# Block sums of v: a reduction on VectorE from a feature-major copy of v, in place of selector products on TensorE, for head pairs 3 to 7

## The edit

For pairs 3 to 7 the twelve products `vs` and the product `vp` go. A second copy of v by feature (128 features of the pair x 768 tokens, 384 KB a pair) is loaded into one buffer `vT`; VectorE sums each 32 tokens in slot 3p-2 and copies the 24 sums to a second place beside them, TensorE turns them with one transpose `vt` in the slot where `vp` was, and ScalarE's copy out of the bank scales by 1/32. Pairs 0 to 2 stay as they were.

```diff
+    FIRST_VT = 3
...
-             ("ks", [128, 2, NB], fp32)],
+             ("ks", [128, 2, NB], fp32), ("vT", [128, S], fp32), ("vT_sums", [128, 2, KA], fp32)],
...
             at = GP * p - 1 if p >= 2 else 3 * p
-            fills_at[at].append(("vs", p))
-            fills_at[at + 1].append(("vp", p))
+            if p < FIRST_VT:
+                fills_at[at].append(("vs", p))
+            fills_at[at + 1].append(("vp" if p < FIRST_VT else "vt", p))
...
                 load_v(p)
+                if p >= FIRST_VT:
+                    if p > FIRST_VT:
+                        sp.wait_ge(vT_reduced, p - FIRST_VT)
+                    sp.wait_ge(q_in[p % NQB], 16 * (p // NQB + 1))
+                    sp.dma_start(vT[:, :], vT_in[p]).then_inc(vT_in_done, 16)
                 if 2 <= p < 2 + KC:
...
-                    a.activation(vsum[0:KA, p % 2, :], src[0:KA, 0:2 * D], ACT.Copy).then_inc(vsum_ready, 1)
+                    a.activation(vsum[0:KA, p % 2, :], src[0:KA, 0:2 * D], ACT.Copy,
+                                 scale=1.0 if u[0] == "vp" else 1.0 / BLOCK).then_inc(vsum_ready, 1)
...
+            for i in range(2):
+                vv.memset(vT_sums[:, i, NB:KW], 0.0).then_inc(vT_set, 1)
...
+            def value_sums(p):
+                if p >= FIRST_VT + 2:
+                    dve.wait_ge(vsum_ready, p - 1)
+                dve.wait_ge(vT_in_done, 16 * (p - FIRST_VT + 1))
+                vv.tensor_reduce(out=vT_sums[:, p % 2, 0:NB], in_=vT[:, :].rearrange("p (n s) -> p n s", s=BLOCK),
+                                 op=ALU.add, axis=AX.X).then_inc(vT_reduced, 1)
+                dve.wait_ge(vT_reduced, p - FIRST_VT + 1)
+                if p < FIRST_VT + 2:
+                    dve.wait_ge(vT_set, 2)
+                vv.tensor_copy(vT_sums[:, p % 2, KW:KA], vT_sums[:, p % 2, 0:NB]).then_inc(vT_summed, 1)
...
                 if i % GP == 2 and i // GP + 1 < NP:
                     key_maxima(i // GP + 1)
+                if i % GP == 1 and FIRST_VT <= i // GP + 1 < NP:
+                    value_sums(i // GP + 1)
...
+                elif what == "vt":
+                    pe.wait_ge(vT_summed, u[1] - FIRST_VT + 1)
+                    pe.wait_ge(vT_set, 2)
...
+                elif what == "vt":
+                    ins = t_.transpose(bk[0:KA, 0:2 * D], vT_sums[:, u[1] % 2, :], ident[:, :])
```

More of the change, by code:

```diff
@@ L20, with attention_mixer_program @@
 BLOCK, WINDOW, TQ = 32, 16, 64
-def attention_mixer_program(nc, qT_in, kT_in, vw_in, w_in, wsT_in, b_spatial, woT_in, w_in2, cw_in2, w_out2,
+def attention_mixer_program(nc, qT_in, kT_in, vw_in, vT_in, w_in, wsT_in, b_spatial, woT_in, w_in2, cw_in2, w_out2,
                             out):
@@ L85, in overlay @@
             return found
-        vw, vs_s, vsum, ks, A_raw, wo2r0, A_l, wo2l0 = overlay(
+        vw, vs_s, vsum, ks, vT, vT_sums, A_raw, wo2r0, A_l, wo2l0 = overlay(
             "space_w",
             [("vw", [KA, NVB, NT, 2 * D], fp32), ("vs_s", [128, 2, 2 * D], fp32), ("vsum", [128, 2, 2 * D], fp32),
-             ("ks", [128, 2, NB], fp32)],
+             ("ks", [128, 2, NB], fp32), ("vT", [128, S], fp32), ("vT_sums", [128, 2, KA], fp32)],
             [("A_raw", [128, 7, 2, 512], fp32), ("wo2r0", [128, 2 * DM], fp32)],
@@ L201, in attention_mixer_program @@
             sem("psel_ready"), sem("eps_ready"))
+        vT_in_done, vT_set, vT_reduced, vT_summed = sem("vT_in"), sem("vT_set"), sem("vT_reduced"), sem("vT_summed")
         floor_ready, vw_clear = sem("floor_ready"), sem("vw_clear")
@@ L254, in bank_no @@
             if n < ATT:
-                return 2 if seq[n][0] in ("vs", "vp") else sum(u[0] not in ("vs", "vp") for u in seq[:n]) % 2
+                return 2 if seq[n][0] in ("vs", "vp", "vt") else sum(u[0] not in ("vs", "vp", "vt") for u in seq[:n]) % 2
             return (2 + n - ATT) % 8
@@ L265, in a_block @@
             return {(0, 0): A11, (1, 0): A12, (1, 1): A22}.get((f // 2, n))
-        empties = {"vs": vs_ready, "vp": vsum_ready, "v": v_relu, "u": u_ready, "s": biased}
+        empties = {"vs": vs_ready, "vp": vsum_ready, "vt": vsum_ready, "v": v_relu, "u": u_ready, "s": biased}
         count, freed, before_it = {}, [], []
@@ L576, in take @@
                     a.activation(vs_s[:, u[1] % 2, :], src[:, 0:2 * D], ACT.Copy).then_inc(vs_ready, 1)
-                elif u[0] == "vp":
+                elif u[0] in ("vp", "vt"):
                     p = u[1]
@@ L1351, in _laid_out @@
     conv = moe2_conv_w.reshape(moe2_conv_w.shape[0], -1, 128).transpose(2, 0, 1).reshape(128, -1)
-    return {"q": by_feature(q), "k": by_feature(k), "vw": v_win, "w_in": moe_w_in,
+    return {"q": by_feature(q), "k": by_feature(k), "vw": v_win, "vT": by_feature(v), "w_in": moe_w_in,
             "wsT": moe_w_spatial.T, "b": moe_b_spatial, "woT": two_rows(moe_w_out.T), "w2": moe2_w_in, "conv": conv,
```

## The program it belongs to

```python
def _attn_ref(q, k, v):                       # q, k, v: (2, 8, 768, 64)
    block, window = (32, 16)
    nb = S // block                           # 24 blocks
    k_sum = k.reshape(B, H, nb, block, D).max(axis=3)
    v_sum = v.reshape(B, H, nb, block, D).mean(axis=3)
    mask_l = np.abs(pos[:, None] - pos[None, :]) < window
    scores_s = scale * np.einsum('bhsd,bhnd->bhsn', q, k_sum) + np.log(block)
    scores_all = np.concatenate([np.where(mask_l, scores_l, -1e9), scores_s], axis=-1)
    a = softmax(scores_all)
    return np.matmul(a, np.concatenate([v, v_sum], axis=2))
# then moe (x @ w_in, relu, norm, spatial product, gate, w_out) on 2 x 768 x 512,
# then moe2 (x @ w_in2, relu, convolution over 3 tokens, sigmoid gate, w_out2)
```

## Baseline

| | |
|---|---|
| median of 3 runs | 337.78 us (336.8 to 339.44) |
| profiled execution, own time | 336.84 us |
| its span | 335.1 us |
| TensorE busy | 325.6 us (97%) |
| VectorE busy | 221.7 us (66%) |
| ScalarE busy | 167.1 us (50%) |
| GpSimd busy | 125.9 us (38%) |
| granted TensorE clock | 0.999 of full speed |
| DMA, bytes over the whole span | 24.72 MB, mean 74 GB/s |

### Its profile

One profiled execution on the slowest core, in us unless ns is written; L12 is line 12 of the kernel. 1 busy time (PEld: TensorE's weight loads), 2 busy tenths in 40 slices (PEclk: granted clock), 3 DMA queues, 4 the chain that ended last, 5 costly groups with the idle time before them and its releaser, 6 DMA issues.

```text
span 335.1 us, 7117 instructions
## 1 busy us (share of the span) xinstructions
PE 325.6 (97%) x2838; PEld 292.6 (87%) x2838; DVE 221.7 (66%) x517; ACT 167.1 (50%) x411; POOL 125.9 (38%) x131
## 2 busy tenths in 40 slices
PE   6898999999999999999999999999999999999995
PEld 6787888889998899889999998989898989999884
DVE  5687886352139980354576786898987677857662
ACT  3687888565233232445601714667736355536532
POOL 7567897756539999302995000000000000000000
PEclk9999999999999999999999999999999999999999
DMA  7778777100303300263000000000000003100005
GB/s 250 222 240 258 241 253 272 42 2 3 127 0 111 94 0 2 69 243 128 0 0 3 0 0 1 2 0 2 0 0 2 0 0 127 63 0 3 1 0 189
DMA packets 9025, 24.72 MB, mean 74 GB/s; under 512 B 1184, under 2 KB 1184, under 8 KB 8992
## 3 DMA queue, kind: packets, MB, share of 16 engines
q1 hardware_dynamic: 8992, 24.26, 22.0%
HBM read 21.11 MB, written 3.15 MB: 72 GB/s over the span
## 4 chain that ended last, share of the span: by engine, by line
PE 88%; DMA 7%; DVE 2%; SPq 1%; issue 0%; DVEq 0%
PE bank L1130 26%; PE bank L1132 26%; PE bank L1131 26%; DMA vw<-in_vw 4%; PE bank L1121 3%; PE bank L1108 3%; PE bank L1088 2%; DMA kT<-in_k 2%; PE bank L1180 1%; DMA qT<-in_q 1%; PE bank L1098 1%; PE bank L1183 1%; DMA out<-obuf_most 1%; SPq L378 0%; DVE obuf_most L955 0%; DVE hbuf L970 0%
## 5 line engine op out<-in xcount | busy, mean ns | idle before, releaser
L610 ACT ACTIVATE P<-P,nmax 128x120 f32<-128x120 f32 x96 | 36.7, 384 | 14.5 <-DVE nmax L846 14.4
L1131 PE MATMUL bank<-wo2l,hg_h 128*128 128x512 f32 x96 | 37.7, 392 | 0.0
L979 DVE SCALAR_TENSOR_TENSOR cbuf<-hbuf,cw,cbuf 128x768 f32<-128x768 f32 x32 | 32.3, 1013 | 6.6 <-ACT cbuf L699 6.4
L1130 PE MATMUL bank<-B_h,A_h 128*128 128x384 f32 x104 | 35.2, 338 | 0.7 <-DVE a L970 0.7
L1132 PE MATMUL bank<-B_h,A_l 128*128 128x384 f32 x104 | 35.0, 336 | 0.0
L1132 PE MATMUL bank<-wsT_h,vn_l 128*128 128x384 f32 x96 | 32.1, 334 | 0.0
L1130 PE MATMUL bank<-wsT_h,vn_h 128*128 128x384 f32 x96 | 32.1, 334 | 0.0
L1131 PE MATMUL bank<-wsT_l,vn_h 128*128 128x384 f32 x96 | 32.1, 334 | 0.0
L527 POOL TENSOR_TENSOR P<-P,rinv 128x480 f32<-128x480 f32 x24 | 23.6, 987 | 17.7 <-DVE rinv L834 17.2
L846 DVE CUSTOM_DVE_ANT_0 P<-bank,mask 128x120 f32<-128x120 f32 x96 | 21.3, 278 | 8.4 <-PE bank L1098 7.9
L553 POOL TENSOR_TENSOR A_l<-A_raw,A_h 128x1024 fp32r<-128x1024 f32 x7 | 18.1, 2629 | 19.5 <-DVE A_raw L886 19.5
(11 more groups left out here) (145 smaller groups left out, 883.8 us busy)
## 6 DMA issues: line engine op xcount, KB each, us to landing
vw<-in_vw SPq DMA_DIRECT2D x16, 288.0 KB, 4.2
kT<-in_k SPq DMA_DIRECT2D x8, 384.0 KB, 5.4
qT<-in_q SPq DMA_DIRECT2D x8, 384.0 KB, 3.6
stage<-in_wsT SPq DMA_DIRECT2D x6, 384.0 KB, 2.9
out<-obuf_most SPq DMA_DIRECT2D x9, 256.0 KB, 2.3
stage<-in_w SPq DMA_DIRECT2D x4, 512.0 KB, 3.5
wo2r<-in_wo SPq DMA_DIRECT2D x4, 512.0 KB, 5.1
wi_most<-in_w_in SPq DMA_DIRECT2D x3, 512.0 KB, 5.2
```

The lines of the kernel that those rows point to most:

```text
L610: a.activation(P[:, i % NP_, j, :], P[:, i % NP_, j, :], ACT.Exp, bias=nmax[:, c:c + 1], scale=-1.0, accum_out=rsum[:, c, 0:1]).then_inc(e ...
L979: vv.scalar_tensor_tensor(out=c, in0=h[:, t:t + S], scalar=cw[:, t * GC + gc:t * GC + gc + 1], in1=c, op0=ALU.mult, op1=ALU.add).then_inc( ...
L1130: t_.matmul(dst, lhs[0](c), rhs[0](c), start=first, stop=False, skip_group_check=more)
L1131: t_.matmul(dst, lhs[0](c), rhs[1](c), start=False, stop=False, skip_group_check=more)
```

## Forecast, written ahead of the run

From 27.8 us on the chain through attention was taken as TensorE back to back, before that loads. Terms -2.0 (fewer products), +3.9 (load of pair 3), +0.7 (bytes) gave +2.6 on 337.8: 340.4 us, range 336.5 to 343.3.

## Measured

The kernel now needs 2.2% more time.

The changed kernel takes 344.25 us (median of 6 runs, 343.14 to 347.06) where the kernel before takes 337.29 us (median of 6 runs beside them; the 337.78 us named earlier were its first three). Some executions of a kernel fall into a slower state, so every ratio in this document compares fast runs alone. The ratio is 1.0216, with a 95% interval of 1.0176 to 1.0256: it is slower by 7 us. The profiled execution took 344.34 us with a span of 342.6 us, 7.5 us more than the span before.

The account below looks back on a forecast made before the run.

Parts of the forecast that it names:

- The direction: Whole kernel: slower, +2.6 us on 337.8; chances 0.38 slower by over 1%, 0.55 within 1%, 0.07 faster by over 1%.
- the main mechanism: Slot 7: VectorE asks for vT(3) at 24.0 us, before its load lands, and stands; the larger term, about +3.9 us.
- the 2.0 us credited for TensorE's freed time: Pairs 3 to 7: five groups of selector products go, at most 4.0 us; half credited, -2.0 us.
- The wait for the load: Slot 7: vT(3) lands at 28.5 us, VectorE stands 4.5 us and sums for 1.0; about +3.9 us.
- The maxima of slot 9: On VectorE, behind the stand and sum: they would start near 34.6 us instead of 30.65, about +3.9 us.
- the landing: Load queue: vT(3) issued after v(3), which leaves at 22.84 us; vT(3) put at 28.5 us.
- VectorE's slack: Attention loop: a period of 8.2 us leaves VectorE about 1.6 us against some 1.0 us of added work a pair.
- The bytes, +0.7 us: Pairs 3 to 5: loads take 8.3 to 9.1 us a pair against the period of 8.2; +0.7 us.
- The forecast's 2.24 MB for a pair: Pairs 3 to 5 each load 2.24 MB with their piece of w_in, at 271 and 246 GB/s: 8.3 to 9.1 us.

## Afterwards

### Why the prediction was wrong

The forecast was 340.4 us with a range to 343.3; the kernel takes 344.25 us. It was a sum: 2.0 us won because TensorE has fewer products, 3.9 us lost because VectorE must wait for the load of pair 3, and 0.7 us lost by the added bytes. The direction and the main mechanism held. Two steps failed: the clock that falls behind a stand was left out (about 2.2 us), and the 2.0 us credited for TensorE's freed time did not come (0 measured). The load also landed 0.9 us later than put.

**The main cause.** VectorE is asked for the sum of pair 3 in slot 7, before its load is there. It stands for 4.80 us, TensorE stands for 4.95 us behind it, and TensorE's clock falls to half for some 10 us. With the change made for pair 3 alone, one load and one sum, the kernel took 345.28 us (ratio 1.0212, the full change 1.0216). With all five sums two slots later and not a byte less it took 337.96 us (1.0016). With the first sum alone put later, VectorE stood 5.82 us for the next pair instead, and the kernel took 344.85 us; with the change begun at pair 4, it stood 5.99 us for pair 4 and took 342.89 us. So it is the first early sum that costs, whichever pair it belongs to.

**The wait for the load: VectorE's own stand was nearly right, its cost at slot 9 was not.** The forecast had `vT` landing at 28.5 us and VectorE standing 4.5 us; it landed at 29.4 us and the stand was 4.80 us. The forecast let `vT` leave right behind `vw`, at 22.84 us. In the trace SyncE needed 1.90 us to issue `vw`, and then waited for the landing of q, behind which the code puts `vT`, so it left at 25.55 us. The later issue is not all of it: with 14 idle products put into TensorE's stand, `vT` left at 24.05 us and the sum still had to wait until 28.84 us. The maxima of slot 9, put at 34.6 us, 3.9 us behind the kernel before, started at 37.38 us, 6.73 us behind it. Of the difference, 0.9 us are the landing, about 1.4 us the low clock up to there (slots 7 to 9 took 6.25 us, and 4.84 us in the kernel with sums but no loads), and 0.6 us were lost before the sum had a part in it. With `vT` issued ahead of `vw` and without the wait for q the kernel took 341.68 us.

**The clock was left out.** The forecast read a stand as lost time alone. In the trace the granted clock was 0.50 from 30 to 38 us. From the maxima of slot 7 to those of slot 10 the changed kernel took 41.27 - 31.13 = 10.14 us; with the sums but without loads it took 35.27 - 27.31 = 7.96 us at full clock. About 2.2 us are thus the clock's, though a wait of 0.26 us for `vT` in slot 10 is in them. A kernel with 44 idle transposes behind the stand had every load and was back at full clock by 36 us: it took 5.42 us from slot 8 to slot 10, where the changed kernel took 7.82 us. Its loads had more time, but the changed kernel waits only those 0.26 us for one here, so the low clock is what holds this stretch up. Whether a clock held up through the stand would save these 2.2 us for the whole kernel was tried with idle work inside the stand. With 14 products slot 10 began 1.8 us sooner, but TensorE then stood 1.88 us in slot 16 for a reason that no view names, and the kernel took 344.36 us. This stays open.

**The credit of 2.0 us for TensorE's freed time was nothing.** With sums and transposes but no loads the kernel took 337.29 us (0.9996, 0.9975 to 1.0017): twelve selector products fewer for each of five pairs, and no gain. The forecast counted on VectorE's slack, 1.6 us per period, to take up a sum of 1.1 us well enough to leave half of the 4.0 us. The slack is not where the sum stands. The chain of the changed kernel shows the way of the delay in slot 16 (start us, us, what):

```profile
56.91 0.96 DVE vT_sums L822
57.90 0.18 DVE vT_sums L827
58.08 0.33 DVE x_l L846
...
58.62 0.28 DVE P L870
...
59.63 0.94 ACT P L619 x5
60.57 0.27 ACT x_h L607
60.84 0.49 ACT pT L614
61.33 0.14 issue
61.47 0.62 PE bank L1132 x4
```

The sum comes ahead of the maxima, ScalarE's exponentials wait for the maxima, ScalarE's copy of the probabilities (`pT`) stands behind the exponentials in its order, and TensorE's transposes wait for that copy, 1.13 us. In the kernel without loads each sum made its slot 0.8 to 1.0 us late. Whether another place in VectorE's order is cheaper is not shown. With the late sums put behind the maxima the kernel took 336.33 us (0.9972) instead of 337.96 us (1.0016), but the intervals overlap, and in its trace the transposes still stand up to 1.29 us for the same copy.

**The bytes, +0.7 us, are too small to be settled.** With the late sums they are all there at a ratio of 1.0016 (0.9986 to 1.0046), and the sums without them are at 0.9996 (0.9975 to 1.0017), a difference of 0.2% (0.7 us) with intervals that overlap: neither nothing nor 0.7 us is excluded. In the traces of the changed kernel and of the one without loads, slots 10 to 23 take the same time to within 0.1 us, which speaks for no cost. Loads without sums did cost 0.8% (341.10 us); the selector products kept in that kernel wait for `vw` (2.99 us before those of pair 4; one execution without those bytes waits 2.51 us in the same place), and the change has removed them from pair 3 on. The forecast's 2.24 MB for a pair are 2240 KB, so 2.29 MB and 8.5 to 9.3 us rather than 8.3 to 9.1, a small slip.

Together: 2.6 forecast, + 0.9 for the landing, + 2.2 for the clock and + 2.0 for the credit (the 0.6 us of slot 6 left out, since most kernels lose 0.3 to 0.8 us there) make 7.7 us, or 7.0 us if the bytes cost nothing; measured are 344.25 - 337.29 = 6.96 us. This is an estimate from single traces, and that it comes so close is partly luck, since the profiled executions differ by some tenths to 2 us in the first slots alone.

### What to carry to other kernels

A new load has two dates, when it can leave the queue and when the in-order engine comes to ask for it, and an operation put into an engine's order before its data is due holds up all that stands behind it; move the asking, not only the load. Work shifted from the bound engine to one with 20% idle time is not free where the loop waits behind it in that engine's order. Here it paid off clearly only for the last pairs, asked for late: 335.6 us (ratio 0.993) with two of them, 336.0 us (0.996) with three; TensorE's filler is dense there, but that this is the reason was not tested by itself. And a stand of TensorE of about 5 us is to be counted with what its clock costs behind it, here about 2 us more.

### What the hardware showed that was not expected

- After a stand of 4.95 us TensorE ran at half clock for about 10 us, though it was busy in most of them, by the profile. A shorter stand can do it too: in the kernel with 14 idle products a stand of 1.88 us at 55.56 us was followed by a clock of 0.50 at 59 to 61 us.
- With 44 idle transposes right behind a stand, from 31.28 us on, the clock was at full again by 36 us, as the stretches of that kernel show:

```profile
32.00:34.00 2.00, 2.00 (x11) 0.50 0.84 285
34.00:36.00 2.00, 2.00 (x17) 0.83 0.95 283
36.00:38.00 2.00, 2.00 (x22) 1.00 0.48 190
```

So dense transposes do lift the clock. The page "TensorE: Matmul & The Clock Gate" of the Trainium skill, Part 4, says that a transpose does not count as busy work in the same way as a product; this trace does not bear that out for float32 transposes of 128x128, and the measurement decides.

- 44 transposes inside a stand kept the clock at 1.00 while they ran, but it fell to 0.51 at 36 to 38 us, behind two stretches of 2 us in which TensorE was busy for 1.27 and 0.92 us.
- The issue of one load of `vw` took SyncE 1.90 us in the changed kernel at 22.94 us, where the others in the same kernel took 0.80 to 1.27 us. The kernel before has one of 1.49 us, at 37.69 us, so this is not of the change; why it varies is open.
